# The magnitudes transposed in the same tiles as K and Q, and copied out by VectorE

## The diff under test

The tiles `k2` and `q2` become 128 columns wide: 96 of turned K or Q, in the order im 0 to 31, re 0 to 47, im 32 to 47, and 32 of magnitudes, dimensions 0 to 31 beside K, and 32 to 47 twice beside Q. `m2` and its three groups of transposes go, so six groups T are left. ScalarE copies rows 0 to 95 of each group to `KT` or `QT` as before. VectorE copies rows 96 to 127 to `MT`: each group of K to two blocks of 32 rows, each group of Q to one, two copies a block. A new semaphore, `m_copied`, counts VectorE's groups; a bank is written again when both engines have copied. The turn of K and Q has three multiplications in place of two, the magnitude step `d6` three in place of two. The places of the steps in a slot are set anew, and the banks of `tr` go by a running count (`tr_at`), as a slot now has 13 uses.

```diff
-TR_BP, TR_PRE = 9, 10
-TR_K, TR_Y = 11, 14
-TR_SLOT = 8
+TURNS = 2 * J // 4
+TR_BP, TR_PRE = TURNS, TURNS + 1
+TR_K, TR_Y = TURNS + 2, TURNS + 5
+TR_SLOT = TURNS + 7
 VPAD = 16
 VW = D + 2 * VPAD
 CG = 32
+LO, REST = slice(0, CG), slice(CG, D)
+ROWS_M = slice(E2, P)
...
 
 
-    att = [(0.2 + 0.45 * i, ("T", i)) for i in range(9)]
-    att += [(1.6, "M"), (3.0, "B"), *score_steps(4.9, 1.9)]
-    att += [(20.8, ("K", 0)), (21.1, ("K", 1)), (21.5, ("K", 2)), (22.9, "U"), (24.8, ("Y", 0)), (25.4, ("Y", 1))]
-    att += [(3.2, "d6"), (4.0, "bp"), (13.2, "pre"), (13.6, "c0"), (15.2, "c1"), (16.8, "c2"),
-            (22.0, "a0"), (22.6, "d0"), (22.65, "d1"), (23.0, "a1"), (24.1, "d2"), (24.2, "d3"), (24.3, "unit"),
-            (25.1, "a2"), (25.5, "d4"), (26.3, "d5")]
+    att = [(at, ("T", i)) for i, at in enumerate((0.2, 0.5, 1.15, 1.8, 2.2, 2.6))]
+    att += [(1.9, "M"), (2.95, "B"), *score_steps(3.9, 1.9, 2.3)]
+    att += [(19.8, ("K", 0)), (20.1, ("K", 1)), (20.5, ("K", 2)), (21.9, "U"), (24.8, ("Y", 0)), (25.4, ("Y", 1))]
+    att += [(3.1, "d6"), (3.3, "bp"), (12.5, "pre"), (12.9, "c0"), (14.5, "c1"), (16.1, "c2"),
+            (21.6, "a0"), (22.2, "d0"), (22.25, "d1"), (22.6, "a1"), (23.7, "d2"), (23.8, "d3"), (23.9, "unit"),
+            (24.7, "a2"), (25.1, "d4"), (25.9, "d5")]
...
-    att = [(0.5 + 0.9 * i, ("T", i)) for i in range(9)]
-    att += [(3.6, "M"), (6.1, "B"), *((9.5 + 3.4 * (at - 9.5), a) for at, a in score_steps(9.5, 1.0))]
+    att = [(0.5 + 1.2 * i, ("T", i)) for i in range(TURNS)]
+    att += [(4.0, "M"), (6.9, "B"), *((9.5 + 3.4 * (at - 9.5), a) for at, a in score_steps(9.5, 1.0, 1.5))]
     att += [(37.2, ("K", 0)), (37.3, ("K", 1)), (37.4, ("K", 2)), (38.5, "U"), (39.5, ("Y", 0)),
             (39.6, ("Y", 1))]
     att += [(5.2, "d6"), (17.75, "bp"), (18.55, "norm")]
...
-        q2, m2 = sb("q2", [P, J, 2, D]), sb("m2", [P, J, 2, D])
-        k2 = sb("k2", [P, J, 2, D])
+        q2, k2 = sb("q2", [P, J, P]), sb("k2", [P, J, P])
...
+        def tr_at(p, i):
+
+            return (p * TR_SLOT + i) % 2 if p >= 0 else i - TR_BP
+
         def tr_value(b, p, i):
 
             if p < 0:
                 return 1
-            return b * (SLOTS * TR_SLOT) + (p * TR_SLOT + i // 2 + 2 - ended(b, p, i))
+            return b * (SLOTS * TR_SLOT // 2) + ((p * TR_SLOT + i + 2 - 2 * ended(b, p, i)) // 2 + 1)
...
+        def turned(bank, face, lo=0, n=E2):
+
+            return free(bank[:], face * HG, [[1, HG], [HQ, NB], [P, 4]], lo, n)
+
+        def tokens_by_face(dst, face, j0, lo=0, n=E2):
+
+            if face:
+                return free(dst[:], FW + UT - 1 - j0, [[UT, HG], [-J, NB], [-1, 4]], lo, n)
+            return free(dst[:], j0, [[UT, HG], [J, NB], [1, 4]], lo, n)
...
         def turn(eng, dst, src, un, done):
 
-            for c in range(2):
-                ins = eng.tensor_tensor(dst[:, :, c, :], src[:], un[:, c], ALU.mult)
-            ins.then_inc(done, 1)
+            re, im = un[:, 0], un[:, 1]
+            eng.tensor_tensor(dst[:, :, CG:CG + D], src[:], re, ALU.mult)
+            eng.tensor_tensor(dst[:, :, 0:CG], src[:, :, LO], im[:, :, LO], ALU.mult)
+            eng.tensor_tensor(dst[:, :, CG + D:E2], src[:, :, REST], im[:, :, REST], ALU.mult).then_inc(done, 1)
...
             def step(b, p, a):
                 if a == "bp":
                     pe.wait_ge(local_ready, per_slot(b, p + 1, 1, 1))
-                    wait(pe, tr_drained[TR_BP % 2], tr_value(b, p, TR_BP) - 1)
+                    wait(pe, tr_drained[tr_at(p, TR_BP)], tr_value(b, p, TR_BP) - 1)
+                    if p >= 0:
+                        pe.wait_ge(m_copied, per_slot(b, p, TURNS, TURNS - 1))
                     nc.tensor.sem_inc(pe_gate, 1)
                     for plane in range(2):
...
                 elif a[0] == "T":
                     i = a[1]
                     if i == 0:
                         pe.wait_ge(k_rot, per_slot(b, p, 1, 1))
-                    if i == 3:
                         pe.wait_ge(m_ready, per_slot(b, p, 1, 1))
-                    if i == 6:
+                    if i == TURNS // 2:
                         pe.wait_ge(q_rot, per_slot(b, p, 1, 1))
-                    wait(pe, tr_drained[i % 2], tr_value(b, p, i) - 1)
+                    wait(pe, tr_drained[tr_at(p, i)], tr_value(b, p, i) - 1)
+                    if i >= 2:
+                        pe.wait_ge(m_copied, per_slot(b, p, TURNS, i - 1))
                     for jj in range(4):
-                        j = (i % 3) * 4 + jj
-                        src = (k2, m2, q2)[i // 3]
-                        src = src[:, j].rearrange("x c d -> x (c d)")
-                        last = nc.tensor.transpose(tr[i % 2][0:E2, jj * P:(jj + 1) * P], src, ident[:])
-                    last.then_inc(tr_filled[i % 2], 1)
+                        last = nc.tensor.transpose(tr[tr_at(p, i)][:, jj * P:(jj + 1) * P],
+                                                   (k2, q2)[i // 3][:, i % 3 * 4 + jj], ident[:])
+                    last.then_inc(tr_filled[tr_at(p, i)], 1)
...
                 elif a[0] == "T":
                     i = a[1]
                     if i == 0:
                         last_y(act, b, p)
-                    act.wait_ge(tr_filled[i % 2], tr_value(b, p, i))
-                    dst = (KT, MT, QT)[i // 3]
+                    act.wait_ge(tr_filled[tr_at(p, i)], tr_value(b, p, i))
                     for face in range(FACES):
-                        src = free(tr[i % 2][0:E2, :], face * HG, [[1, HG], [HQ, NB], [P, 4]])
-                        j0 = i % 3 * 4
-                        if face:
-                            to = free(dst[:], FW + UT - 1 - j0, [[UT, HG], [-J, NB], [-1, 4]])
-                        else:
-                            to = free(dst[:], j0, [[UT, HG], [J, NB], [1, 4]])
-                        ins = nc.scalar.copy(to, src)
-                    ins.then_inc(tr_drained[i % 2], 1)
+                        ins = nc.scalar.copy(tokens_by_face((KT, QT)[i // 3], face, i % 3 * 4),
+                                             turned(tr[tr_at(p, i)], face))
+                    ins.then_inc(tr_drained[tr_at(p, i)], 1)
...
                 elif a == "d6":
 
                     if p >= 0:
-                        dve.wait_ge(tr_filled[5 % 2], tr_value(b, p, 5))
-                    for c in range(2):
-                        ins = nc.vector.scalar_tensor_tensor(out=m2[:, :, c, :], in0=tmp[:, 0], scalar=MAGMAX,
-                                                             in1=tmp[:, 1], op0=ALU.min, op1=ALU.mult)
+                        dve.wait_ge(tr_filled[tr_at(p, TURNS - 1)], tr_value(b, p, TURNS - 1))
+                    nc.vector.scalar_tensor_tensor(out=k2[:, :, ROWS_M], in0=tmp[:, 0, :, LO], scalar=MAGMAX,
+                                                   in1=tmp[:, 1, :, LO], op0=ALU.min, op1=ALU.mult)
+                    for to in (E2, E2 + D - CG):
+                        ins = nc.vector.scalar_tensor_tensor(out=q2[:, :, to:to + D - CG], in0=tmp[:, 0, :, REST],
+                                                             scalar=MAGMAX, in1=tmp[:, 1, :, REST], op0=ALU.min,
+                                                             op1=ALU.mult)
                     ins.then_inc(m_ready, 1)
...
+                        dve.wait_ge(tr_filled[tr_at(p, 2)], tr_value(b, p, 2))
                     turn(nc.vector, k2, kn, un, k_rot)
                 elif a == "rq":
                     dve.wait_ge(ld_q, per_slot(b, p + 1, 16, 16))
                     if p >= 0:
-                        dve.wait_ge(tr_filled[8 % 2], tr_value(b, p, 8))
+                        dve.wait_ge(tr_filled[tr_at(p, TURNS - 1)], tr_value(b, p, TURNS - 1))
                     turn(nc.vector, q2, qn, un, q_rot)
+                elif a[0] == "T":
+                    i = a[1]
+                    if i == 0:
+                        last_y(dve, b, p)
+                    dve.wait_ge(tr_filled[tr_at(p, i)], tr_value(b, p, i))
+                    for rows in (0, CG) if i < 3 else (2 * CG,):
+                        for face in range(FACES):
+                            ins = nc.vector.tensor_copy(tokens_by_face(MT, face, i % 3 * 4, rows, CG),
+                                                        turned(tr[tr_at(p, i)], face, E2, CG))
+                    ins.then_inc(m_copied, 1)
...
                 elif a == "B":
                     count[0] = 0
-                    for g in (4, 5):
-                        dve.wait_ge(tr_drained[g % 2], tr_value(b, p, g))
+                    dve.wait_ge(m_copied, per_slot(b, p, TURNS, TURNS))
```

More of the change, by code:

```diff
@@ L93, in parts, with score_steps @@
     return K1 // KM if F_O1 <= f < F_W else K2 // KM if f >= F_O2 else 1
-def score_steps(start, every):
+def score_steps(start, every, head):
     at = [start + every * i for i in range(STEPS)] + [start + every * (STEPS - 1) + 1.0]
     steps = [(at[i], ("S", i)) for i in range(STEPS)]
-    steps += [(at[0] - 1.5, ("L", 0))]
```

(73 more changed lines are left out.)

15 lines of the change are left out of this document (7 added, 8 removed).

## The computation

```python
mag = np.sqrt(a_re * a_re + a_im * a_im)
scale = np.minimum(mag, 0.999) / (mag + 1e-06)
a_re_n, a_im_n = (a_re * scale, a_im * scale)
for t in range(S):
    new_re = ar * S_re - ai * S_im          # ar, ai: a_re_n, a_im_n of token t
    new_im = ar * S_im + ai * S_re
    S_re, S_im = (new_re + kv, new_im)      # kv = outer(k[t], v[t])
    y[:, :, t] = np.einsum('bhd,bhde->bhe', q[:, :, t], S_re)
...
x = (silu(x @ w_gate) * (x @ w_val)) @ w_out                      # 3072 x 384, d_ff 1536
x = np.maximum(np.maximum(x @ w1, x @ w2), x @ w3) @ w_out        # d_ff 768
```

## The kernel as it stood

| what | value |
|---|---|
| time, median of 3 runs | 1407.9 us (1406.4 to 1408.64) |
| the profiled execution's own time | 1405.97 us |
| its span | 1404.2 us |
| TensorE matmul busy | 1284.9 us, 92% of the span |
| VectorE busy | 782.6 us, 56% |
| ScalarE busy | 497.0 us, 35% |
| GpSimd busy | 529.7 us, 38% |
| mean granted TensorE clock | 0.977 of full speed |
| chain that ended last | TensorE 79%, VectorE 8%, GpSimd 5%, issue 4% |

### One profiled run, no edit

The page is one execution under the profiler, slowest core; times in us unless marked ns, Lnnn a source line. Parts: engine busy times, 40 slices in busy tenths (PEclk is TensorE's granted clock), DMA queues, the critical chain, the costliest instruction groups (busy, mean ns, idle before and its releaser), DMA issues.

```text
span 1404.2 us, 31127 instructions
## 1 busy us (share of the span) xinstructions
PE 1284.9 (92%) x12416; PEld 824.3 (59%) x12416; DVE 782.6 (56%) x1189; ACT 497.0 (35%) x1088; POOL 529.7 (38%) x722
## 2 busy tenths in 40 slices
PE   0477689999999999999999999999999999999998
PEld 0376546656565656666565656666565666665555
DVE  7877666564757546564757546564757555341101
ACT  2433434334343434334343344334343342321100
POOL 4505082633545453633555452633544452000000
PEclk9996789999999999999999999999999999999999
DMA  9600101010010101010010101010010100000000
GB/s 197 233 15 14 44 2 35 11 35 27 2 43 2 49 14 35 11 35 27 2 43 2 50 14 35 11 35 27 2 43 2 48 13 2 10 1 17 1 0 17
DMA packets 43248, 42.27 MB, mean 30 GB/s; under 512 B 27600, under 2 KB 32976, under 8 KB 43088
## 3 DMA queue, kind: packets, MB, share of 16 engines
q1 hardware_dynamic: 39632, 35.40, 9.2%
q10 hardware_dynamic: 3456, 4.72, 0.9%
HBM read 35.39 MB, written 4.72 MB: 29 GB/s over the span
## 4 chain that ended last, share of the span: by engine, by line
PE 79%; DVE 8%; POOL 5%; issue 4%; ACT 2%; DMA 1%; SPq 0%; DVEq 0%; ACTq 0%; POOLq 0%
PE mo L450 27%; PE mo L464 16%; PE mo L457 14%; PE mo L471 7%; PE tr L512 3%; PE sc L545 3%; POOL chain_tmp L331 2%; PE sc L576 2%; PE mo L479 2%; PE sc L551 1%; DMA un<-in_a_im_dram 1%; PE tr L596 1%; POOL un L332 1%; PE sc L538 1%; PE tr L605 1%
## 5 line engine op out<-in xcount | busy, mean ns | idle before, releaser
L464 PE MATMUL mo<-x2T,w_sb 128*128 128x384 f32 x864 | 298.4, 494 | 4.7 <-ACT x2T L651 4.7
L464 PEld LDWEIGHTS mo<-x2T,w_sb 128*128 128x128 f32 x864 | 157.9, 190 | 107.3 <-ACT x2T L651 7.1
L450 PE MATMUL mo<-xT,wg_sb 128*128 128x384 f32 x576 | 207.9, 498 | 0.0
L450 PE MATMUL mo<-xT,wv_sb 128*128 128x384 f32 x576 | 205.8, 494 | 0.0
L457 PE MATMUL mo<-h,wo_sb 128*128 128x384 f32 x576 | 198.5, 490 | 0.0
L886 DVE TENSOR_TENSOR QT<-QT,MB 96x768 f32<-96x768 f32 x96 | 100.2, 1044 | 86.1 <-PE sc L545 52.8
L450 PEld LDWEIGHTS mo<-xT,wg_sb 128*128 128x128 f32 x576 | 107.2, 193 | 66.1 <-issue 2.4
L457 PEld LDWEIGHTS mo<-h,wo_sb 128*128 128x128 f32 x576 | 105.0, 190 | 63.5 <-issue 1.4
L450 PEld LDWEIGHTS mo<-xT,wv_sb 128*128 128x128 f32 x576 | 104.4, 190 | 61.2
L755 ACT COPY MK<-KT 96x768 f32<-96x768 f32 x80 | 74.0, 926 | 180.9 <-DVE KT L876 180.7
L876 DVE TENSOR_TENSOR KT<-KT,MB 96x768 f32<-96x768 f32 x96 | 118.2, 1231 | 1.6 <-DVE h L857 1.5
(11 more groups left out here) (138 smaller groups left out, 1805.8 us busy)
## 6 DMA issues: line engine op xcount, KB each, us to landing
kn<-in_k_dram SPq DMA_DIRECT2D x16, 288.0 KB, 4.4
qn<-in_q_dram SPq DMA_DIRECT2D x16, 288.0 KB, 4.4
out_dram<-x2T ACTq DMA_DIRECT2D x24, 192.0 KB, 1.9
un<-in_a_re_dram SPq DMA_DIRECT2D x15, 288.0 KB, 3.1
un<-in_a_im_dram SPq DMA_DIRECT2D x15, 288.0 KB, 3.3
w_sb<-in_moe_w_dram SPq DMA_DIRECT2D x3, 1152.0 KB, 15.1
vc<-in_v_dram SPq DMA_DIRECT2D x32, 72.0 KB, 2.3
vraw<-in_v_dram SPq DMA_DIRECT2D x32, 72.0 KB, 2.3
```

Source lines behind the costliest of these rows:

```text
L450: last = nc.tensor.matmul(mo[bank][:, 0:TOK], w[:, c, g * P:(g + 1) * P], xT[:, c, :], start=c == 0, stop=c == KM - 1)
L464: last = nc.tensor.matmul(mo[bank][:, 0:TOK], w3_sb[i][:, c, g * P:(g + 1) * P], x2T[:, c, :], start=c == 0, stop=c == KM - 1)
```

## Forecast, written ahead of the run

The prediction took TensorE to bound the fourteen steady slots; 22 us of transposes saved, less 3 for late Q, 4 in early slots and 6 at the phase transpose, gave -9 us: 1399 us, range 1386 to 1413.

## Measured

The kernel now needs 3.5% more time.

The changed kernel took 1458.14 us (1457.35 to 1458.97), the kernel before 1407.7 us in the same comparison: a ratio of 1.0353, 95% interval 1.0335 to 1.0371. It is slower by 50 us, where 9 us of gain were forecast.

A forecast was written before the change was run, and what follows sets the result against it.

The forecast's parts named there:

- The 12 transposes: TensorE, fourteen steady slots: 12 of 36 transposes gone save 1.6 us a slot, 22 us in all.
- VectorE's 18 copies: VectorE, each slot: 18 added copies of 256 columns at 0.33 us, 6 us, in a stretch where it had idled.
- The early slots: Two early slots, VectorE nearly full: 6 us each can show, part hides behind waits for GpSimd; about 4 us lost.
- The late first scaling of Q: VectorE: copies delay block products and magnitude step, so Q's first scaling ends about when TensorE wants it; about 3 us lost.
- The phase transpose: TensorE arrives nearly 4 us sooner against 1.6 us slack, GpSimd giving back 1 to 2; six or seven slots, 6 us lost.
- the sum: Whole run: -22 + 3 + 4 + 6 = -9 us, so 1399 us.
- The way to slower that was named: GpSimd's chain slowed beside VectorE's copies 21 us, late Q 14, early slots 12, less 22: +25, 1433 us; slower 0.20.

The follow-up runs named there:

- The kernel without the two waits: Changed transposes and copies with all later places as before the change, and magnitude step d6 moved from 3.2 to 11.6 on VectorE: 1391.68 us, ratio 0.9876.

## Review

### Why the prediction was wrong

The main cause of the measured outcome: the change moved the steps behind the transposes forward in TensorE's order, by up to one unit of 2 us on top of the transposes saved, while what they wait for, GpSimd's chain and VectorE's first scaling of Q, came later than before, not sooner. In the twelve steady slots 3 to 14 TensorE waited 22.5 us for the scaling of Q and 22.3 us for the phase transpose's input, where neither had cost anything, and the granted clock fell behind each of these waits. Those slots took 994.2 instead of 944.4 us. Of the 50 us, TensorE's waits made +44 (the two, and 6 us more at the last expert block, less some small ones that went), the transposes saved -20, and its other matmuls, running 58 us at the lower clock instead of 3.4, +26. With the steps put back to their old places, the transposes and copies kept as changed, the kernel took 1411.8 us; with the magnitude step also moved behind the scaling on VectorE, 1391.7 us, a ratio of 0.9876 to the kernel before.

Point by point:

- The 12 transposes were said to be worth 1.6 us a slot, 22 us. That held: the transposes took 20 us less in the twelve slots, 1.7 us in each, and 1.7 us less in the last slot. There nothing waited for GpSimd's chain or for Q, and the stretch took 2.6 us less. The kernel without the two waits was 17 us faster than the one before although its early slots lost 8 us.
- VectorE's 18 copies were put at 6 us a slot, in its idle time. They took 7.6 us (0.42 us each instead of the 0.33 taken from ScalarE) and did no harm by themselves in the steady slots: with 12 of the 18 left out the kernel still took 1455.6 us. The early slots were put at +4 us and cost 6.9, of which all but 0.8 went with those 12 copies.
- The late first scaling of Q was put at 3 us over the run, as the copies would bring it about to the time when TensorE wants it. It cost 22.5 us, 3.8 us in each of six even slots. The failing step named the delay by the copies alone. It had no term for TensorE's first score step ending sooner (11.7 instead of 15.5 us into an even slot), nor for the block products starting later (10.2 instead of 7.9 us), as they need the last transposed group, and being stretched. The change had moved GpSimd's scan beside them, and there six products took 3.90 instead of 1.89 us and the magnitude step 2.46 instead of 1.43 us. In the Trainium skill, "SBUF — State Buffer", section "Who interferes with whom", says that a VectorE operation with two inputs in SBUF contends with GpSimd's reads; these durations agree. That the scan's start matters, and not the number of copies, is shown: the phase steps alone put back cut the wait from 3.8 to 2.1 us in an even slot, and 12 copies left out cut nothing. What was left was the order on VectorE: with all steps put back and the magnitude step behind the scaling there was no wait.
- The phase transpose was put at 1 us of wait in six or seven slots and waited 3.7 to 3.8 us in six. The lead of nearly 4 us was right (8.6 instead of 12.2 us after the slot's first transpose). The failing step gave 1 to 2 us back by GpSimd's earlier start. The chain started later instead, 2.6 us ahead of that transpose and not 4.1, took the same 14.7 us, and ended 12.1 instead of 10.6 us after it. A likely reason is VectorE's order: the state update had come ahead of the decay steps of the next slot, which feed the chain, so these waited for TensorE's state matmuls (the first ran at 746.30 us, behind the state at 743.98). With the phase steps alone put back the chain still ended at 12.1 us; with all old places it ended at 10.8 in the same slot, and the phase transposes waited 1.4 us in twelve slots. That this one order makes the 1.5 us was not run by itself.
- The granted clock was not in the sum at all. That was the second large error, about 26 us: with idle matmuls put into the two waits, and nothing delivered sooner, the kernel took 1442.1 us instead of 1458.1, and a unit of six expert matmuls behind the wait 2.20 instead of 3.66 us.
- The way to slower that was named (1433 us) had the right places and nearly the right size for GpSimd's chain, 3 us in seven slots, but not for its reason: the chain was not slowed beside VectorE's copies. It gave Q 1 us a slot, and it too left the clock out.

### What to carry to other kernels

Work taken off the engine that is the bottleneck lets it arrive sooner at every later step; before such a step is also moved forward in its order, look for the chain on the other engines that feeds it, with durations as they will be when those engines run side by side. In an in-order queue, put work that nothing needs soon (here the magnitudes of the next slot) behind the work that the bottleneck is waiting for: that one move was worth 20 us. On TensorE a wait of some microseconds has a second price in the granted clock, so count waits by the slowed units behind them as well.

### What the runs showed of the hardware

- A VectorE copy of 32 x 256 fp32 from the transposes' bank took 422 ns on average; ScalarE's copy of 96 x 256 from the same bank took about 371 ns.
- A 128-column stationary tile did not slow the transposes: eight in 1.04 us, as with 96 columns. A weight load took about 140 ns instead of 127.
- A wait of 1.9 us was followed by the lower clock in some slots and not in others: with all later places put back, two even slots, each with such a wait for Q, took 73.0 us at a granted clock of 1.00 and 74.7 us at 0.98. After the waits of 3.7 to 3.8 us of the changed kernel every one of the twelve slots showed it.
